# VectorE instead of GpSimd subtracts the low halves of the second weights in a routed two-layer network

**Profile.** How to read it: one execution, slowest core, us unless ns; L and a number is a source line. 1 busy time by engine, 2 the same in 40 slices (tenths; PEclk the granted TensorE clock), 3 DMA queues, 4 the chain that set the end, 5 groups by cost and what they waited for, 6 DMA issues and landing times. The chain is left out here.

```text
span 1023.7 us, 19223 instructions
## 1 busy us (share of the span) xinstructions
PE 977.5 (95%) x6652; PEld 873.5 (85%) x6652; DVE 650.5 (64%) x1625; ACT 505.5 (49%) x1025; POOL 389.4 (38%) x316
## 2 busy tenths in 40 slices
PE   7999739999999999999999999999999999999996
PEld 5888627988998899889988999899988998899995
DVE  5777767668566857676667666766677566742321
ACT  3555403365636563556345644555355536563653
POOL 5767402234332434243423342344234423433333
PEclk9999858999999999999999999999999999999999
DMA  8999804032001400050004100410041002200000
GB/s 321 324 327 327 309 31 165 1 119 78 2 28 49 146 0 31 0 191 4 31 0 164 31 31 0 164 31 31 0 164 31 31 0 108 86 0 32 1 1 31
DMA packets 32757, 87.54 MB, mean 86 GB/s; under 512 B 3280, under 2 KB 3408, under 8 KB 32720
## 3 DMA queue, kind: packets, MB, share of 16 engines
q1 hardware_dynamic: 25424, 68.16, 18.8%
q0 software_dynamic: 3840, 12.59, 3.8%
q10 hardware_dynamic: 3456, 6.29, 1.6%
HBM read 74.44 MB, written 12.58 MB: 85 GB/s over the span
## 5 line engine op out<-in xcount | busy, mean ns | idle before, releaser
L559 PE MATMUL bank<-sb_yTh,sb_w_in_h 128*128 128x384 f32 x512 | 177.1, 346 | 0.0
L1242 POOL TENSOR_TENSOR sb_wb0l<-sb_w_out_raw,sb_wb0h 128x512 fp32r<-128x512 f32 x64 | 89.9, 1405 | 219.1 <-ACT sb_wb0h L654 219.1
L561 PE MATMUL bank<-sb_yTh,sb_w_in_l 128*128 128x384 f32 x512 | 172.4, 337 | 0.0
L560 PE MATMUL bank<-sb_yTl,sb_w_in_h 128*128 128x384 f32 x512 | 171.9, 336 | 0.0
L1242 POOL TENSOR_TENSOR sb_wb1l<-sb_w_out_raw,sb_wb1h 128x512 fp32r<-128x512 f32 x64 | 87.9, 1373 | 143.8 <-ACT sb_wb1h L654 143.6
L1058 DVE SCALAR_TENSOR_TENSOR bank<-bank,sb_h_pos 128x384 f32<-128x384 f32 x128 | 72.2, 564 | 93.4 <-ACT bank L740 90.5
L736 ACT ACTIVATE sb_h_neg<-bank 128x384 f32<-128x384 f32 x128 | 62.7, 490 | 77.8 <-PE bank L561 76.6
L559 PEld LDWEIGHTS bank<-sb_yTh,sb_w_in_h 128*128 128x128 f32 x512 | 96.5, 188 | 2.5
L560 PEld LDWEIGHTS bank<-sb_yTl,sb_w_in_h 128*128 128x128 f32 x512 | 96.4, 188 | 2.4
L561 PEld LDWEIGHTS bank<-sb_yTh,sb_w_in_l 128*128 128x128 f32 x512 | 96.1, 188 | 0.0
L1242 POOL TENSOR_TENSOR sb_wb1l<-sb_w_raw,sb_wb1h 128x512 fp32r<-128x512 f32 x32 | 41.2, 1286 | 93.1 <-ACT sb_wb1h L654 93.1
(11 more groups left out here) (257 smaller groups left out, 2647.1 us busy)
## 6 DMA issues: line engine op xcount, KB each, us to landing
sb_w_raw<-in_moe_w SPq DMA_DIRECT2D x14, 2048.0 KB, 10.5
sb_qk_in<-in_qk SPq DMA_DIRECT2D x24, 512.0 KB, 6.9
sb_kv_in<-in_kv SPq DMA_DIRECT2D x24, 512.0 KB, 5.7
x_rows<-sb_x_out ACTq DMA_DIRECT2D x24, 256.0 KB, 6.2
sb_w_in_raw<-in_w_in SPq DMA_DIRECT2D x16, 256.0 KB, 5.9
sb_w_out_raw<-in_w_out SPq DMA_DIRECT2D x16, 256.0 KB, 7.2
sb_w_raw<-in_moe_w SPq DMA_DIRECT2D x4, 1024.0 KB, 6.3
sb_tables<-in_consts SPq DMA_DIRECT2D x1, 774.0 KB, 5.0
```

Of the source, the lines that this page charges most:

```text
L559: mm(o, high[:, j, :], a[0][:, j, :], start=(j == 0), stop=False)
L560: mm(o, high[:, j, :], a[1][:, j, :], start=False, stop=False)
L561: last = mm(o, low[:, j, :], a[0][:, j, :], start=False, stop=(j == KT - 1))
L1242: gp.tensor_tensor(wb[i % 2][1][:, :], raw, wb[i % 2][0][:, :].bitcast(F32), ALU.subtract).then_inc(wb_lo, 1)
```

**Starting point.**

| | before |
|---|---|
| time, median of 3 | 1025.45 us (1024.79 to 1025.71) |
| profiled execution: time | 1025.47 us |
| profiled execution: span | 1023.7 us |
| TensorE matmul busy | 977.5 us (95%), granted clock 0.98 |
| VectorE busy | 650.5 us (64%) |
| ScalarE busy | 505.5 us (49%) |
| GpSimd busy | 389.4 us (38%) |

**Reference program.**

```python
def _moe_ref(x, w_gate, w1, w2):          # N = 3072, D = 512, E = 8, F = 1024
    cap = N // E
    flat = (x @ w_gate).flatten()
    for idx in np.argsort(-flat):
        tok, e = int(idx) // E, int(idx) % E
        if assigned[tok] >= 0 or counts[e] >= cap:
            continue
        assigned[tok] = e
        counts[e] += 1
    for e in range(E):
        mask = assigned == e
        out[mask] = np.maximum(x[mask] @ w1[e], 0.0) @ w2[e]

def _moe2_ref(x, w_in, w_out):            # d_ff = 2048
    h = x @ w_in
    g = np.where(h > 0.0, h, np.exp(np.minimum(h, 0.0)) - 1.0)
    return g @ w_out

def reference(**kwargs):
    x = _attn_ref(q, k, v)                # as 3072 rows of 512
    return _moe2_ref(_moe_ref(x, ...), ...)
```

**Patch.** The subtraction that writes the low half of a tile of w2 or w_out moves from GpSimd to VectorE. In the ReLU steps it stands at the end of VectorE's step, behind the subtraction for the next w1 tile; in the ELU steps it stands behind the low half of the hidden tile. GpSimd keeps the gathers and the scatters.

```diff
--- before.py
+++ after.py
@@ -1044,6 +1044,12 @@
                 vec.tensor_tensor(wa[i % 2][1][:, :, :], w1_raw[:, :, i * P:i * P + P], wa[i % 2][0][:, :, :].bitcast(F32),
                                   ALU.subtract).then_inc(wa_lo, 1)
 
+            def split_b(g, i):
+
+                dve.wait_ge(wb_hi, g + 1)
+                raw = w2_raw[:, i, :] if i < N1 else w_out_raw[:, i - N1, :]
+                vec.tensor_tensor(wb[i % 2][1][:, :], raw, wb[i % 2][0][:, :].bitcast(F32), ALU.subtract).then_inc(wb_lo, 1)
+
             def nothing():
                 pass
 
@@ -1061,6 +1067,7 @@
                         split_a(i + 2 - STEPS, slot + 1)
                     dve.wait_ge(h_hi, g + 1)
                     vec.tensor_tensor(hid[i % 3][1][:, :], h, hid[i % 3][0][:, :].bitcast(F32), ALU.subtract).then_inc(h_lo, 1)
+                    split_b(g, i)
                 else:
                     beside()
                     dve.wait_ge(h_hi, g + 1)
@@ -1236,27 +1244,14 @@
                     gp.indirect_dma_start(out=out[:, :], out_offset=bass.IndirectOffsetOnAxis(ap=idx_cur[:, t:t + 1], axis=0),
                                           in_=o_rows[:, t, :], in_offset=None).then_inc(rows_moved, 16)
 
-            def split_b(g, i):
-                pool.wait_ge(wb_hi, g + 1)
-                raw = w2_raw[:, i, :] if i < N1 else w_out_raw[:, i - N1, :]
-                gp.tensor_tensor(wb[i % 2][1][:, :], raw, wb[i % 2][0][:, :].bitcast(F32), ALU.subtract).then_inc(wb_lo, 1)
-
             def slot(j, more):
-                g = j * STEPS
-                for i in range(2, STEPS):
-                    if more and i == N1 + 9:
-                        gather(j + 1)
-                    split_b(g + i, i)
                 if more:
-                    split_b(g + STEPS, 0)
-                    split_b(g + STEPS + 1, 1)
+                    gather(j + 1)
                 scatter(j)
 
             pool.wait_ge(x_st[0], 16 * (TILES // 2))
             pool.wait_ge(x_st[1], 16 * (TILES // 2))
             gather(0)
-            split_b(0, 0)
-            split_b(1, 1)
             with pool.Fori(0, E - 1) as j:
                 slot(j, True)
             slot(E - 1, False)
```

**Effect.** Run time went up by 4.4%.

The changed kernel takes 1072.47 us (median of 5 runs, 1069.00 to 1073.11) against 1025.43 us: ratio 1.0445, 95% interval 1.0427 to 1.0463. It is slower, by 47 us where 29 us were forecast, and outside the forecast range. The profiled execution took 1069.09 us, and its span is 43.4 us longer than before.

What follows compares the result with a forecast made beforehand. The prediction took TensorE as the limit in the eight expert slots. Its terms, 18 + 6.6 + 4.2 + 2.5 - 2.0, gave 29.3 us lost, so 1054 us, range 1044 to 1062.

Steps and rivals of the forecast that it cites:

- the place in VectorE's order: ReLU steps: VectorE waits for ScalarE's copy, subtracts, then starts the digit; TensorE stands 0.43 us, six digits, seven slots: 18 us.
- the first digit of a slot: Slot start: the output copy queues behind the same wait for ScalarE's copy; 1.1 us in six slots, 6.6 us lost.
- The count of an expert's rows, in the ELU steps: ELU steps: TensorE already waits for the count, so the subtraction's 0.60 us all shows; 4.2 us lost.
- The waits for GpSimd: Expert slots: TensorE's waits for the even low halves from GpSimd go; 2.0 us gained.
- The one-hot steps: One-hot steps, VectorE busy nearly throughout: the added subtraction may cost some 2.5 us by the same lag.
- The strongest way to the other side: TensorE has slack before the digit's spread, only GpSimd waits vanish: about 1023 us; chances given: faster 0.03, same 0.04.

**Why the prediction had the direction right and the size wrong.**

The loss of 47 us has two causes that nearly add: the place of the subtraction in VectorE's order (29.5 us when that alone was mended), which was forecast, and the length of VectorE's loop body, whose code must be fetched anew at each jump back (19.0 us when that alone was mended), which was not. With both mended, the kernel takes 1025.10 us against 1025.77 us before.

**The main cause, the place in VectorE's order, was forecast.** Beside the steps of a slot VectorE and TensorE search the next expert's rows digit by digit. The prediction said that in a ReLU step VectorE would stand for ScalarE's late copy, subtract, and only then begin the digit of the search, so that TensorE waits 0.43 us in six digits of seven slots, 18 us. Measured: 0.45 us in 42 digits, 19 us. With the subtraction put behind the digit's first part, and nothing else changed, the kernel fell from 1072.47 to 1042.98 us. By the traces about 19 us of that are the later digits and about 4 us the first digits. The cost is one of order: the same work on the same engine is free when it stands where that engine waits anyway.

**The step that failed: the first digit of a slot, taken as 1.1 us in six slots, 6.6 us.** It cost 3.0 us in six slots, 18 us. As far as it was reasoned, from the copy and the subtraction that queue up, the size was right: with VectorE's loop over the slots written out, it cost 1.24 us. What failed is that the prediction gave VectorE's jump back at a slot's end no cost and did not look at the loop's length: 24 more instructions made the loop body too long to be at hand at the jump back. The evidence is direct: 24 increments without any work, added to the kernel before, made it 15.2 us slower and gave the same instruction packets (26 in 600 us, none before) and stands of VectorE of 2.3 to 2.7 us at a slot's start, which no semaphore ends. From the branch to VectorE's next record it is 2.8 to 3.1 us with the longer bodies and 0.30 to 0.34 us before. Writing out the loop of the changed kernel took off 19.0 us.

The Trainium skill, "Runtime: NRT & Kernel Launch", section "Instruction fetch mechanics", says that a taken branch whose target lies outside the small window of code at hand must wait for a DMA fetch. These traces agree in kind: a packet behind each branch and a stand of 1.7 to 2.7 us appear together in the loops of 341 and 342 records a pass, and neither in the loop of 317. They do not show where between these the limit lies.

**A second price of the same stand: the clock.** After TensorE had stood 2.63 us, its granted clock was 0.50 for a time, and twelve down matmuls took 3.87 us instead of 2.32 us. In the profiled execution this came in three of six slots and cost about 4.1 us; with the loop written out it did not come. That execution took 1069.09 us, and the median is 1072.47 us; how many such slots the other executions had was not recorded.

**The count of an expert's rows, in the ELU steps, taken as 0.60 us in seven slots, 4.2 us.** Measured 0.87 us, 6.1 us. The direction was right; why it is not 0.60 us was not traced. **The waits for GpSimd, taken as 2.0 us gained.** Measured about 4.4 us: 0.45 us in each of seven slots and two waits of 0.6 us in the last.

**The one-hot steps, taken as 2.5 us lost.** They cost nothing: TensorE's starts are not later there. The prediction added VectorE's subtraction to a stretch where VectorE was busy nearly throughout, and held its other durations constant. But beside GpSimd's subtractions a one-hot comparison took 1502 ns on average, and it takes 951 ns without. Two in a step are 1.1 us shorter, more than the 0.60 us that came in; that this alone is the reason was not tested.

**The strongest way to the other side**, enough slack before the digit's spread, did not come in the kernel as changed. With both costs removed, the order and the jump, it came: 1025.10 us against 1025.77 us, no difference that can be measured. Moving the work off GpSimd gains nothing even then: what the waits for GpSimd give back (about 4.4 us) goes on the later count (6.1 us in the changed kernel, 5.5 us with both costs removed).

The forecast terms sum to 29.3 us; the kernel with the loop written out, which has only what the forecast spoke of, is 27.7 us slower. That they come so close is in part luck: there the digits (19 us against 18), the first digits (8.0 against 6.6) and the count (5.4 against 4.2) cost more than forecast, and the one-hot steps (0 against 2.5) and the waits for GpSimd (4.4 gained against 2.0) offset that. The part that was missing is the code, with the clock behind it: 19.0 us by writing out the loop of the changed kernel.

**What to carry to other kernels.**

Before work is moved to an engine that has idle time, see what that engine waits for at the very place where the work is put: an instruction that must wait for a late input holds back everything behind it in order, and here the same 0.6 us of work cost TensorE 0.45 us a step ahead of the digit's first part and nothing behind it. Count the instructions of a loop body too: if the trace shows no instruction packets in the loop, a few instructions more can bring them at each jump back, and a wait at the loop's edge that the trace puts down to "issue", to nothing that it shows, with a packet inside it, is the sign. When an engine is relieved, expect its neighbour's durations to change as well.

**What the runs showed of the hardware.**

Some of VectorE's instructions got faster when GpSimd stopped subtracting. Groups of VectorE, kernel before and then after: busy us, mean ns of one, idle before.

```profile
L1027 DVE TENSOR_TENSOR sb_onehot<-sb_consts,sb_row_in 128x768 f16<-128x768 f32 x28 | 40.9, 1502 | 0.0
L988 DVE SCALAR_TENSOR_TENSOR sb_pos_t<-sb_run_tied,bank,sb_tied 128x24 f32<-128x24 f32 x8 | 9.2, 1147 | 0.0
```

```profile
L1027 DVE TENSOR_TENSOR sb_onehot<-sb_consts,sb_row_in 128x768 f16<-128x768 f32 x28 | 25.5, 951 | 0.0
L988 DVE SCALAR_TENSOR_TENSOR sb_pos_t<-sb_run_tied,bank,sb_tied 128x24 f32<-128x24 f32 x8 | 1.9, 243 | 0.0
```

A tiny instruction of 24 elements a partition took 1147 ns instead of 243 ns. In the kernel before, such a one runs from 653.18 for 1.28 us, and GpSimd's subtraction from 653.12 for 1.30 us: VectorE ends with it. In the kernel before with the longer loop body, where GpSimd also subtracts, the one-hots took 1502 ns again; in the three other runs, where it does not, 952 ns. Added up one by one, VectorE's instructions take 697.6 us before and 763.9 us after, 66.3 us more, and the 192 subtractions alone are 133.0 us. So about 67 us came back, 15 of them in the one-hots; the others were not traced one by one.

The Trainium skill, "SBUF — State Buffer", section "Who interferes with whom", says that a VectorE instruction with two inputs in SBUF contends with a GpSimd instruction that reads SBUF, for a pair of ports that they share and that it calls an exclusive lock. The one-hots, with two such inputs (1502 ns against 951 ns), and the pair at 653 us, where VectorE's later instruction ends with GpSimd's, agree with that.
